# One block for attention and MLP, and second-layer outputs staged in the columns of x

### What does this kernel compute?

```python
# attention: q, k, v are (2, 8, 768, 64), proj is (64, 6)
q_bucket, k_bucket = bits(q @ proj > 0), bits(k @ proj > 0)     # 6 bits each
scores = where(q_bucket == k_bucket, q @ k.T / 8, -1e9)
attn = exp(scores - max(scores)); attn = attn / (sum(attn) + 1e-9)
x = (attn @ v) as (1536 tokens, 512)
# layer 1: w_in (512, 2048), w_out (2048, 512)
h = x @ w_in;  g = max(h, 0) + alpha * min(h, 0);  x = g @ w_out
# layer 2: the same shapes, a rational activation
h = x @ w_in
P = a0 + a1*h + a2*h**2 + a3*h**3
Q = 1 + |b0|*|h| + |b1|*h**2
out = (P / (Q + 1e-6)) @ w_out
```

### What was edited?

The two blocks become one: every engine runs its attention part and goes on with its MLP part. TensorE itself gives the four credits of `s_hfree`, and before its first `up`s it waits for the parts of attention that these read or overwrite. SyncE waits for the three copies of attention's end before it loads further weights. VectorE does the first `prelu` ahead of the reciprocals of the last pair. The outputs of layer 2 go into `y`, a float32 view at the address of `x_hi`, at the columns of the tile whose last `up` has read them, in place of `stage`; the waits for the stores before are gone.

```diff
+        y = nc.alloc_sbuf_tensor_at("y", [P, DK * TOK], F32, offset=(nc.sbuf_base + 31) // 32 * 32)
         x_hi = sb_in(outer, "x_hi", [P, DK * TOK], F32R)
...
+            ALL_HALVES = turned(HEADS - 1)
...
-            block = att.enter_context(nc.Block())
-            @block.sync
-            def _(sp):
+            def attention_sync(sp):
...
-            s_out = [sem(f"s_out{u}") for u in range(2)]
+            s_out = sem("s_out")
...
+            def y_rows(t, d):
+                return y[:, bass.ds(t * NT + d * TOK, NT)]
...
-            block = mlp.enter_context(nc.Block())
-            @block.sync
-            def _(sp):
+            def mlp_sync(sp):
...
                 for u in range(2):
-                    sp.sem_inc(s_out[u], 16)
-                for u in range(2):
                     sp.wait_ge(s_den[u], 16 * PAIRS)
+                sp.wait_ge(s_copied, 3)
                 load(w_in1, w_out1, EARLY, EARLY)
...
                         sp.wait_ge(s_acc[d], TILES + t + 2)
                         row = t * NT + d * P
-                        sp.dma_start(out[row:row + P, :], stage[:, d % 2]).then_inc(s_out[d % 2], 16)
-                for u in range(2):
-                    sp.wait_ge(s_out[u], 16 * (2 * TILES + 1))
+                        sp.dma_start(out[row:row + P, :], y_rows(t, d)).then_inc(s_out, 16)
+                sp.wait_ge(s_out, 16 * 4 * TILES)
...
                     pe.wait_ge(s_hfree, chunk(layer, t, f) + 1)
+                    if layer == 0 and isinstance(t, int) and t == 0:
+                        if f == 0:
+                            pe.wait_ge(s_xlo, PAIRS - 1)
+                            pe.wait_ge(s_a_free, ALL_HALVES)
+                        if f == 2:
+                            pe.wait_ge(s_plo, KC * HEADS - 1)
...
                 pe.sem_inc(s_down, 2)
+                pe.sem_inc(s_hfree, 4)
                 for f in range(LAG):
                     up(0, 0, f)
...
-                            act.wait_ge(s_out[d % 2], 16 * (2 * t + d // 2 + 1))
-                            nc.scalar.activation(stage[:, d % 2], acc[d][:], ACT.Copy).then_inc(s_acc[d], 1)
+                            nc.scalar.activation(y_rows(t, d), acc[d][:], ACT.Copy).then_inc(s_acc[d], 1)
...
-                            dve.wait_ge(s_out[d % 2], 16 * (2 * t + d // 2 + 1))
-                            dve.tensor_copy(stage[:, d % 2], acc[d][:]).then_inc(s_acc[d], 1)
+                            dve.tensor_copy(y_rows(t, d), acc[d][:]).then_inc(s_acc[d], 1)
...
-                dve.sem_inc(s_hfree, 4)
...
+                prelu(0, 0)
                 reciprocals(dve, PAIRS - 1)
-                prelu(0, 0)
                 prelu(0, 1)
...
+            block = mlp.enter_context(nc.Block())
+            @block.sync
+            def _(sp):
+                attention_sync(sp)
+                mlp_sync(sp)
+            @block.tensor
+            def _(pe):
+                attention_tensor(pe)
+                mlp_tensor(pe)
...
```

More of the change, by code:

```diff
@@ L426, in _, with attention_tensor @@
                 over_pairs(sp, pair)
-            @block.tensor
-            def _(pe):
+            def attention_tensor(pe):
                 def use(kind, slot, jj, c, n):
@@ L567, in _, with attention_scalar @@
                 over_pairs(pe, pair)
-            @block.scalar
-            def _(act):
+            def attention_scalar(act):
                 def split_qk(u, jj):
@@ L660, in _, with attention_gpsimd @@
                 nc.scalar.activation(neg_a[:], ab_raw[:, 0:4], ACT.Copy, scale=-1.0).then_inc(s_coef, 1)
-            @block.gpsimd
-            def _(pool):
+            def attention_gpsimd(pool):
                 def split_qk(u, jj):
@@ L782, in _, with attention_vector @@
                 over_pairs(pool, pair)
-            @block.vector
-            def _(dve):
+            def attention_vector(dve):
                 dve.memset(pj[:], 0.0).then_inc(s_pj0, 1)
@@ L1001, in _, with mlp_gpsimd @@
                         row = t * NT + d * P
-                        sp.dma_start(out[row:row + P, :], stage[:, d % 2]).then_inc(s_out[d % 2], 16)
-                for u in range(2):
-                    sp.wait_ge(s_out[u], 16 * (2 * TILES + 1))
-            @block.gpsimd
-            def _(pool):
+                        sp.dma_start(out[row:row + P, :], y_rows(t, d)).then_inc(s_out, 16)
+                sp.wait_ge(s_out, 16 * 4 * TILES)
+            def mlp_gpsimd(pool):
                 pool.wait_ge(s_stage_in, 32 * EARLY)
@@ L1034, in _, with mlp_tensor @@
                     nc.gpsimd.tensor_tensor(weight(3, f), SLOTS[slot][1], weight(2, f), ALU.subtract).then_inc(s_w, 1)
-            @block.tensor
-            def _(pe):
+            def mlp_tensor(pe):
                 def up(layer, t, f):
@@ L1096, in block_done, with mlp_scalar @@
                     eng.wait_ge(s_down, chunk(layer, t, FC - 1) + 1 + 2)
-            @block.scalar
-            def _(act):
+            def mlp_scalar(act):
                 act.preload_act_table_set("natural_log_exp_and_others")
@@ L1171, in _, with mlp_vector @@
                 over_tiles(act, tile)
-            @block.vector
-            def _(dve):
+            def mlp_vector(dve):
                 def low(layer, t, f):
@@ L1284, in _ @@
                 over_tiles(dve, tile)
+            block = mlp.enter_context(nc.Block())
[7 more added lines that the diff above has]
+                mlp_tensor(pe)
+            @block.scalar
+            def _(act):
+                attention_scalar(act)
+                mlp_scalar(act)
+            @block.gpsimd
+            def _(pool):
+                attention_gpsimd(pool)
+                mlp_gpsimd(pool)
+            @block.vector
+            def _(dve):
+                attention_vector(dve)
+                mlp_vector(dve)
 def _constants():
```

### What did one profiled run look like?

One profiled execution on the slowest core, in us unless ns is written; L12 is line 12 of the kernel. 1 busy time (PEld: TensorE's weight loads), 2 busy tenths in 40 slices (PEclk: granted clock), 3 DMA queues, 4 the chain that ended last, 5 costly groups with the idle time before them and its releaser, 6 DMA issues.

```text
span 834.0 us, 11608 instructions
## 1 busy us (share of the span) xinstructions
PE 804.7 (96%) x3665; PEld 649.1 (78%) x3665; DVE 559.9 (67%) x886; ACT 416.6 (50%) x639; POOL 278.0 (33%) x365
## 2 busy tenths in 40 slices
PE   8889999999999799999999999999999999999996
PEld 6668878878877688888888888887888788887884
DVE  5568888888876456444344434449888888879885
ACT  1547867777778611102110211037666766667663
POOL 5346755755653599500000066672000000000000
PEclk9989999999999999999999999999999999999999
DMA  6456565565564253200000023320000100010001
GB/s 177 110 141 168 156 173 155 154 172 147 159 152 107 74 163 114 63 1 1 0 1 1 13 76 101 91 88 12 1 1 1 50 0 0 0 50 2 0 1 50
DMA packets 34409, 60.96 MB, mean 73 GB/s; under 512 B 10076, under 2 KB 12612, under 8 KB 34372
## 3 DMA queue, kind: packets, MB, share of 16 engines
q1 hardware_dynamic: 34372, 60.49, 26.9%
HBM read 29.51 MB, written 3.19 MB: 39 GB/s over the span
## 4 chain that ended last, share of the span: by engine, by line
PE 58%; DVE 3%; ACT 2%; issue 1%; DMA 1%; DVEq 0%; ACTq 0%
PE ps_h L1054 30%; PE acc L1073 28%; DMA out<-stage 1%; DVE work L1212 1%; ACT work L1130 0%; DVE num L1200 0%; ACT work L1127 0%; DVE g_lo L1177 0%; DVE work L1206 0%; DVE num L1216 0%; DVE den_q L1193 0%; DVE x_lo L1225 0%; ACT g_hi L1107 0%; ACT work L1116 0%; ACT num L1118 0%
## 5 line engine op out<-in xcount | busy, mean ns | idle before, releaser
L1107 ACT ACTIVATE g_hi<-num 128x512 fp32r<-128x512 f32 x96 | 60.9, 635 | 211.9 <-PE acc L1073 200.3
L1183 DVE TENSOR_SCALAR num<-ps_h,alpha_sb 128x512 f32<-128x512 f32 x48 | 36.1, 751 | 135.4 <-PE ps_h L1054 135.4
L812 DVE TENSOR_REDUCE row_max<-ps_a 128x1 f32<-128x384 f32 x192 | 98.1, 552 | 37.2 <-PE ps_a L444 36.4
L590 ACT ACTIVATE ps_s<-ps_s 128x768 f32<-128x768 f32 x96 | 76.6, 798 | 61.2 <-PE ps_s L487 60.9
L840 DVE TENSOR_TENSOR p_lo<-ps_s,p_hi 128x768 fp32r<-128x768 f32 x96 | 90.8, 948 | 11.0 <-ACT p_hi L597 9.7
L597 ACT ACTIVATE p_hi<-ps_s 128x768 fp32r<-128x768 f32 x96 | 77.8, 811 | 3.4
L1054 PE MATMUL ps_h<-x_hi,w_late_in_hi 128*128 128x512 f32 (+1 forms) x288 | 78.9, 396 | 0.0
L1054 PE MATMUL ps_h<-x_lo,w_late_in_hi 128*128 128x512 f32 (+1 forms) x288 | 78.8, 396 | 0.0
L1054 PE MATMUL ps_h<-x_hi,w_late_in_lo 128*128 128x512 f32 (+1 forms) x288 | 78.8, 396 | 0.0
L1115 ACT ACTIVATE den_q<-ps_h,abs_b 128x512 f32<-128x512 f32 x48 | 33.1, 690 | 87.4 <-PE ps_h L1054 81.2
L1177 DVE TENSOR_TENSOR g_lo<-num,g_hi 128x512 fp32r<-128x512 f32 x96 | 69.8, 727 | 8.2 <-ACT g_hi L1107 1.4
(11 more groups left out here) (137 smaller groups left out, 1719.7 us busy)
## 6 DMA issues: line engine op xcount, KB each, us to landing
stage<-in_w_in SPq DMA_DIRECT2D x26, 256.0 KB, 2.8
stage<-in_w_out SPq DMA_DIRECT2D x26, 256.0 KB, 2.7
raw<-in_qk SPq DMA_DIRECT2D x16, 384.0 KB, 3.1
q<-hi SPq DMA_DIRECT2D x32, 192.0 KB
k<-hi SPq DMA_DIRECT2D x32, 192.0 KB
v_raw<-in_v SPq DMA_DIRECT2D x16, 192.0 KB, 2.9
qa<-hi SPq DMA_DIRECT2D x16, 192.0 KB
ka<-hi SPq DMA_DIRECT2D x16, 192.0 KB
```

The costliest lines, as they stand in the source:

```text
L590: nc.scalar.activation(p32, p32, ACT.Exp, scale=float(D) ** -0.5).then_inc(s_exp, 1)
L812: dve.tensor_reduce(row_max[slot][:, i, c:c + 1], ps_a[:, i, 0:HALF], AX.X, ALU.max).then_inc(s_a_free, 1)
L1107: nc.scalar.activation(g_hi[f % 2][:], num[f % 4][:], ACT.Copy).then_inc(s_ghi, 1)
L1183: dve.tensor_scalar(num[f % 4][:], h, 0.0, alpha_sb[:, f:f + 1], ALU.min, ALU.mult).then_inc(s_step, 1)
```

### What were the times without the change?

| what | value |
|---|---|
| time, median of 3 runs | 836.64 us (834.67 to 836.89) |
| the profiled execution: time, span | 835.8 us, 834.0 us |
| mean granted TensorE clock | 0.994 |
| TensorE matmul (PE) busy | 804.7 us, 96% |
| VectorE (DVE) busy | 559.9 us, 67% |
| ScalarE (ACT) busy | 416.6 us, 50% |
| GpSimd (POOL) busy | 278.0 us, 33% |
| HBM read, written | 29.51 MB, 3.19 MB |

### Faster or slower?

The kernel now needs 0.88% less time.

The new kernel takes 828.61 us (median of 4 runs, 827.95 to 829.70), the kernel before on the same chip 836.33 us (median of 4, 834.67 to 836.89). The ratio is 0.9912 with a 95% interval of 0.9896 to 0.9929: 7.7 us faster, where 5.3 us were forecast, and 1.0 us under the forecast range.

A forecast was written before the change was run, and what follows sets the result against it. The prediction took TensorE, busy 96% of the span, as the bound; seam 3.0, tile boundaries 1.2 and tail 1.4 made 5.6 us, of which 5.3 was kept, giving 831.3 us, range 829.6 to 834.0 us.

The forecast's parts named there:

- The seam: Between attention and MLP: TensorE's 3.11 us idle goes, as it needs only GpSimd's x_lo and starts at about 286.5; minus 3.0 us.
- The weight loads and reciprocals: At the seam: SyncE's loads still wait for the denominators but are chunks ahead; reciprocals move behind the first activation work.
- The tile boundaries: Layer 2: ScalarE's 2.05 us wait for an output transfer goes, and TensorE's 0.71 us stall; minus 1.2 us at two boundaries.
- The tail: After the last matmul: VectorE's last copy starts at about 829.35, not 830.79, and the last transfer leaves 1.4 us sooner.
- the closer transfers: In the tail: four output transfers lie nearer together, which may return some tenths of the gain.
- waits that reappear later in the stream: Allowance, with the closer transfers, for keeping 5.3 us of the 5.6 us sum.
- The strongest way to the other side: Seam or loops: instruction waits in straight-line code exceed 3.11 us plus the remaining gain, about 839 us; slower by over 0.3%: 0.04.

### Why the direction was right and the size too small

The measured outcome is 836.33 to 828.61 us, and most of it has three causes that are shown in the first pair of traces and, for the waits, with each part changed alone: TensorE no longer stands at the seam of the two blocks (2.86 us in the trace), the output copies of layer 2 no longer wait for transfers at two tile boundaries (0.91 and 0.94 us), and the last copy no longer waits for one (1.49 us). That is 6.2 us, where 5.3 us were forecast, and it alone would have brought 830.1 us, inside the forecast range of 829.6 to 834.0 us. The other 1.5 us of the 7.7 us between the medians, which put the time outside that range, are not shown to be an effect of the change: the prediction had no term for them. What the traces show beside the three places is that attention, whose work is the same in all these kernels, ends up to 4.6 us apart across eight profiles, and that the clock fell behind the seam in some executions of kernels that have the pause, at 1.69 us each; how much of the 1.5 us either makes is open.

Each change alone was timed. With only the merged block the kernel took 832.87 us, with only the outputs in the columns of x 834.3 us, beside 837.1 us for the kernel before. The gains by the medians, 4.2 and 2.8 us, add up to 7.0, and so do those by the ratios of the runs, 3.5 us each; the same new kernel measured again beside them gave 8.4 us (828.7). With some 1.5 us to either side of each the parts are consistent with the whole.

Point by point:

- The seam. Forecast: the first MLP matmul can start when GpSimd's x_lo is done, minus 3.0 us. Right in mechanism and in size by the trace: idle 3.11 to 0.27 us, released by x_lo, 2.86 us. Of these, 2.10 us come from the merged block and 0.76 us from TensorE giving the credits itself: with VectorE giving them in the merged block the distance from the last attention matmul to the first MLP matmul was 1.53 us, against 0.77 in the new kernel and 3.63 before. The prediction put at nothing what the clock does behind the pause. TensorE's granted clock fell right behind the 3.11 us of idleness in two of the three profiles of kernels that have it (0.57 in one stretch of 4 us; 0.84 and 0.74 in two), and each time the following stretch was 1.69 us longer (96.84 against 95.15 us). In the four profiles with the blocks merged (idle 0.24 to 1.02 us) and in one with 14 matmuls put into the pause it stayed at 1.00. If two in three is the rate, the seam is worth 2.86 + 1.1 = 4.0 us in the mean, an estimate; the merged block alone gave 3.5 us by the ratio (2.2 to 4.9), which holds both 4.0 and 2.86. The mean granted clock of whole runs points the same way, 0.9956 over 25 runs with the blocks merged against 0.9943 over 54 with two blocks and the pause left empty; but over the 12 runs with the pause filled it was 0.9944, and filling changed the time by only 0.6 us (ratio 0.9992, 0.9971 to 1.0014). So the fall of the clock is shown in two executions, with its price there; that the pause causes it, and the mean price, are not settled. The clock fell once behind a shorter wait as well, of 1.78 us inside attention, in the kernel with the outputs alone changed. The Trainium skill, page "TensorE: Matmul & The Clock Gate", section "What's actually happening", gives the array two clocks and 1.2 GHz as the one after idleness; the traces agree, with 2.04 us for four matmuls behind the pause against 1.17 us in the execution where the clock stayed up.
- The weight loads and reciprocals. Forecast: loads keep their place and are chunks ahead, the reciprocals stay off TensorE's path. Right: from the first MLP matmul to the first output copy of layer 2 it is 363.95 us before and 363.96 us after.
- The tile boundaries. Forecast: 0.71 us for one and 1.2 us for both, since the elementwise work no longer waits for an output transfer. The mechanism was right, and with the outputs alone changed both stalls were gone; the term was mis-sized. It measured 0.91 + 0.94 = 1.85 us. The idle time in brackets is counted from the modelled end of the matmul before, 0.39 us after its start, while the next one would have come 0.23 us after that start: 0.16 us of each stall is hidden there. The first matmul behind a stall also holds its successor longer: this starts 0.34 us after it at the first boundary (662.81 to 663.15 us) and 0.30 us at the second (752.59 to 752.89 us), and not 0.23. So the stalls shown as 0.62 and 0.71 us cost 0.89 and 0.94 us, against 0.91 and 0.94 measured.
- The tail. Forecast: 1.4 us, and some tenths back for four transfers nearer together. Measured 1.49 us in the first pair of traces (5.11 to 3.62 us); nothing came back.
- The deduction. The three terms, 3.0, 1.2 and 1.4 us, made 5.6 us, and 5.3 were kept "for the closer transfers and for waits that reappear later in the stream". That step failed: no wait reappeared, as the two stretches that the change leaves alone behind the seam (363.95 and 363.96 us, 1.62 and 1.61 us) agree within 0.01 us, and the tail gave its full 1.49 us.
- The range. Its lower end of 829.6 us allowed 7 us of gain. The prediction names nothing for the spread of the part that the change doesn't touch, or for the clock behind the pause. The first pair of traces differs by 1.60 us in attention. A difference of that size needs no change of the program: the same new program, profiled twice, had its last attention matmul at 284.32 and 286.40 us, and the kernel before had it at 285.92 and 283.06 us.

The strongest way to the other side, TensorE or its feeders waiting for instructions in the longer stream, did not occur: at the seam the idle time before the first MLP matmul was 0.24 to 1.02 us in the four profiles with the blocks merged, and it was released by GpSimd's x_lo or by the credits.

### What carries over to other kernels?

A pause between two phases is worth its idle time plus what the clock may do behind it; compare the same matmuls on either side of it in more than one execution before pricing it. Price a stall by the starts of the matmuls around it, and not by the idle time in the bracket, which leaves out 0.2 to 0.3 us of each here. A forecast range needs the spread of the untouched part, which was over 4 us across the eight profiles here, so compare traces from mark to mark and not by their spans.

### What did the runs show of the hardware?

- The spread before the seam goes in part with the granted clock in the first 60 us. The four profiles with a reduced clock both in 25 to 35 us (0.83) and in 45 to 55 us (0.66) have their last attention matmul at 285.92, 286.40, 286.92 and 287.70 us, the latest with the further dip at 272 to 275 us; the four with one such dip (0.83) or none at 283.06, 284.16, 284.32 and 285.12 us. It is not all: two profiles with the one dip in 25 to 35 us, of the kernel before and of the merged kernel with VectorE's credits, have their first head's output copied at 53.44 and 53.41 us, and still end attention 2.06 us apart. What decides which an execution gets was not tried.
- VectorE's queue increments a semaphore before the copies ahead of it in the program have ended, where the increment is an instruction of its own: with VectorE giving the credits in the merged block, TensorE was released 0.1 us after the first of three copies began and 2.6 us before the last ended. An increment that has to follow the work can't be left to such an instruction.
- VectorE and GpSimd slow each other at the seam. In the new kernel two copies of 64x768 took 2.12 us together while GpSimd subtracted (1.95 us for the first of its two subtractions); before the change the same copies took 1.13 us, with no instruction of GpSimd beside them, and GpSimd's subtraction 1.29 us. The lines are of the timeline after; the last is of a narrower window, which shows the second of the two copies by itself:

```profile
286.09 1.95 POOL L1008 TENSOR_TENSOR w_early_in_lo<-stage,w_early_in_hi 128x512 fp32r<-128x512 f32 x1
...
286.34 2.12 DVE L885 COPY work<-o_sb 64x768 f32<-64x768 f32 x2
...
286.91 1.55 DVE L885 COPY work<-o_sb 64x768 f32<-64x768 f32 x1
```

and of the timeline before:

```profile
287.79 1.13 DVE L889 COPY work<-o_sb 64x768 f32<-64x768 f32 x2
...
290.53 1.29 POOL L1015 TENSOR_TENSOR w_early_in_lo<-stage,w_early_in_hi 128x512 fp32r<-128x512 f32 x1
```

The Trainium skill, page "SBUF — State Buffer", section "SBUF: two separate sides", says that VectorE, in instructions of certain kinds, and GpSimd hold a shared pair of ports for a whole instruction, while the other waits. The trace agrees: the first of the two copies took 0.54 us, as before, and the second 1.55 us, ending 0.42 us after GpSimd's subtraction. It cost TensorE nothing, since the stretch behind the seam kept its length.
